# Last stage of an attention, MoE and FFN kernel: chunks of the FFN started ahead of its loop and gated inside the MoE's last tile

**Trace summary.** The page is one execution under the profiler, slowest core; times in us unless marked ns, Lnnn a source line. Parts: engine busy times, 40 slices in busy tenths (PEclk is TensorE's granted clock), DMA queues, the critical chain, the costliest instruction groups (busy, mean ns, idle before and its releaser), DMA issues.

```text
span 1115.8 us, 18740 instructions
## 1 busy us (share of the span) xinstructions
PE 1100.6 (99%) x5952; PEld 942.0 (84%) x5953; DVE 424.8 (38%) x1089; ACT 377.8 (34%) x781; POOL 326.1 (29%) x441
## 2 busy tenths in 40 slices
PE   9999999999999999999999999999999999999998
PEld 9999999987888888888878888888888888888887
DVE  5566666685122233212264223223223222322222
ACT  3666666643222233222344222222222222222222
POOL 8888888645641212212121001001001001000100
PEclk9999999999999999999999999999999999999999
DMA  9999999237111133211142001001001000000101
GB/s 222 217 258 236 239 229 229 72 124 264 38 47 47 47 108 127 75 47 38 38 147 89 20 1 56 19 0 47 27 1 47 19 9 28 9 0 1 38 1 38
DMA packets 57392, 92.04 MB, mean 82 GB/s; under 512 B 7936, under 2 KB 32768, under 8 KB 57344
## 3 DMA queue, kind: packets, MB, share of 16 engines
q1 hardware_dynamic: 51584, 72.56, 24.3%
q0 software_dynamic: 5760, 18.89, 4.8%
HBM read 72.02 MB, written 19.41 MB: 82 GB/s over the span
## 4 chain that ended last, share of the span: by engine, by line
PE 91%; DVE 4%; ACT 2%; issue 2%; DMA 1%; ACTq 0%; DVEq 0%; POOL 0%; SPq 0%; POOLq 0%
PE psum L981 8%; PE psum L982 8%; PE psum L983 8%; PE psum L972 8%; PE psum L974 8%; PE psum L973 8%; PE psum L789 5%; PE psum L938 4%; PE psum L940 4%; PE psum L913 4%; PE psum L915 4%; PE psum L914 4%; PE psum L939 4%; PE psum L764 2%; PE psum L925 2%
## 5 line engine op out<-in xcount | busy, mean ns | idle before, releaser
L1643 DVE TENSOR_TENSOR g<-psum,g 128x512 f32<-128x512 f32 x96 | 66.3, 691 | 295.0 <-ACT g L1176 295.0
L1176 ACT ACTIVATE g<-psum 128x512 f32<-128x512 f32 x96 | 57.4, 598 | 307.5 <-PE psum L974 304.0
L972 PE MATMUL psum<-x2T,win_hi 128*128 (+1 forms) x384 | 149.6, 390 | 2.3 <-DVE g L1643 2.3
L981 PE MATMUL psum<-w_hi,gT_hi 128*128 128x512 f32 x384 | 151.3, 394 | 0.0
L983 PE MATMUL psum<-w_hi,gT_lo 128*128 128x512 f32 x384 | 149.6, 390 | 0.0
L982 PE MATMUL psum<-w_lo,gT_hi 128*128 128x512 f32 x384 | 149.6, 389 | 0.0
L974 PE MATMUL psum<-x2T,win_lo 128*128 (+1 forms) x384 | 149.5, 389 | 0.0
L973 PE MATMUL psum<-x2T,win_hi 128*128 (+1 forms) x384 | 149.4, 389 | 0.0
L721 POOL DMA_INDIRECT out<-o_out,out_rows x20 | 21.5, 1075 | 412.6 <-ACT o_out L1189 408.1
L789 PE MATMUL psum<-v_sb,pT 128*128 128x73 f32 x704 | 105.9, 269 | 2.4 <-DVE pT L1397 1.2
L1385 DVE CUSTOM_DVE_ANT_0 s_msk<-psum,mask_sb 128x260 f32<-128x260 f32 (+1 forms) x192 | 75.0, 403 | 70.6 <-PE psum L753 38.2
(11 more groups left out here) (229 smaller groups left out, 1988.5 us busy)
## 6 DMA issues: line engine op xcount, KB each, us to landing
qk_raw<-qkT SPq DMA_DIRECT2D x64, 384.0 KB, 8.2
stage<-w SPq DMA_DIRECT2D x12, 1024.0 KB, 6.8
x<-y_rows SPq DMA_DIRECT2D x24, 256.5 KB, 2.7
vT_sb<-vT SPq DMA_DIRECT2D x16, 384.0 KB, 9.4
v_sb<-vP SPq DMA_DIRECT2D x16, 384.0 KB
x_rows<-x_sb SPq DMA_DIRECT2D x16, 384.0 KB, 5.7
win_raw<-w_in SPq DMA_DIRECT2D x16, 256.0 KB, 10.3
stage<-w_out SPq DMA_DIRECT2D x4, 1024.0 KB, 6.6
```

What stands on the lines that cost most here:

```text
L972: pe.matmul(bank, wh, hi, start=(c == 0), stop=False)
L981: pe.matmul(psum[:, OB[t], :], gh, hi, start=(f == 0), stop=False)
L1643: dve.tensor_tensor(g32[:, f % 2, :], psum[:, FB[f % 2], :], g32[:, f % 2, :], ALU.mult)\
```

**Starting point.**

- time, median of 3 (lowest to highest): 1119.03 us (1118.63 to 1119.1)
- the profiled execution: its time, its span: 1117.76 us, 1115.8 us
- TensorE matmul busy: 1100.6 us, 99% of the span
- granted TensorE clock: 0.998
- VectorE, ScalarE, GpSimd busy: 38%, 34%, 29%
- TensorE busy from 560 to 588 us: 25.40 of 28.00 us
- TensorE busy from 588 to 600, and from 600 to 1100 us: 12.00 of 12.00, 500.00 of 500.00 us
- gate product on VectorE (L1643), mean: 0.691 us
- sigmoid (L1176) and rounding of a chunk (L1180) on ScalarE, mean: 0.598 us, 0.620 us

**Task.**

```python
def _moe_ref(x, modality_id, w_gate, modality_bias, w1, w2):      # (..., D = 512, E = 8, F = 1024)
    logits = x @ w_gate + modality_bias[modality_id]
    e_idx = np.argmax(logits, axis=1)
    ...
    for e in range(E):
        mask = e_idx == e
        h = np.maximum(x[mask] @ w1[e], 0.0)
        out[mask] = gate_w[mask, None] * (h @ w2[e])

def _moe2_ref(x, w_in, w_out):                                    # 3072 x 512, 512 x 2048, 2048 x 512
    h = x @ w_in
    g = h * (1.0 / (1.0 + np.exp(-1.702 * h)))
    return g @ w_out
```

**Patch.**

`LEAD` is 4: `ffn_up` of chunks 2 and 3 and `ffn_down` of chunks 0 and 1 of group 0 stand ahead of the loop over groups, and the loop body begins at chunk 4 and ends with chunk 3 of the next group. `TURN_AFTER` is two chunks later. `gate_chunk` is cut in two on ScalarE (`sigmoid`, `round_chunk`) and on VectorE (`gate_product`, `chunk_low`). For chunks 0 and 1 the sigmoid and the product stand ahead of the first quarter of w_out and of the last tile's `gated`; the rounding, the low part and the other three quarters follow later. The waits of ScalarE for the last down projection and of TensorE for the last `gated` go.

```diff
--- before.py
+++ after.py
@@ -64,6 +64,7 @@
     F2C = F2 // P
     GT = BANK // P
     GROUPS = NTILE // GT
+    LEAD = 4
     YW = DM + 1
     EARLY = N - BANK
     SCALE = 1.0 / float(np.sqrt(D))
@@ -357,7 +358,7 @@
 
         OB, FB, X2B = (2, 3, 4, 5), (0, 1), (6, 7)
 
-        TURN_AFTER = {3 + 2 * t: t for t in range(GT)}
+        TURN_AFTER = {5 + 2 * t: t for t in range(GT)}
 
         block = ctx.enter_context(nc.Block())
 
@@ -1007,15 +1008,16 @@
             ffn_up(0, 0)
             ffn_up(0, 1)
             down(last + 1, run_of(last + 1))
-            pe.wait_ge(y_moved, last + 2 + PRIMED)
-            pe.sem_inc(waited_pe, 1)
+            for f in range(2, LEAD):
+                ffn_up(0, f)
+                ffn_down(0, f - 2)
             with pe.Fori(0, GROUPS - 1) as g:
-                for f in range(2, F2C + 2):
+                for f in range(LEAD, F2C + LEAD):
                     ffn_up(g + f // F2C, f % F2C)
                     if f in TURN_AFTER:
                         turn_x2(g + 1, TURN_AFTER[f])
-                    ffn_down(g, f - 2)
-            for f in range(2, F2C):
+                    ffn_down(g + (f - 2) // F2C, (f - 2) % F2C)
+            for f in range(LEAD, F2C):
                 ffn_up(GROUPS - 1, f)
                 if f - 2 < F2C - 4:
                     ffn_down(GROUPS - 1, f - 2)
@@ -1169,15 +1171,22 @@
                 act.copy(view[:, :, t * P:(t + 1) * P], psum[:, X2B[t % 2], :].rearrange("p (c k) -> p c k", c=CH))\
                    .then_inc(x2T_high, 1)
 
-            def gate_chunk(g, f):
+            def sigmoid(g, f):
                 n = g * F2C + f
                 act.wait_ge(f_ready, n + 1)
                 act.wait_ge(gT_split, n + (G_FREE - 1))
                 act.activation(g32[:, f % 2, :], psum[:, FB[f % 2], :], ACT.Sigmoid, scale=1.702)\
                    .then_inc(sig_ready, 1)
+
+            def round_chunk(g, f):
+                n = g * F2C + f
                 act.wait_ge(g_ready, n + (1 + G_FREE))
                 act.wait_ge(gT_used, n + (GT_FREE - 3))
                 act.copy(gT_hi[:, f % 4, :], g32[:, f % 2, :]).then_inc(gT_high, 1)
+
+            def gate_chunk(g, f):
+                sigmoid(g, f)
+                round_chunk(g, f)
 
             def move_out(g):
                 for t in range(0, GT, 2):
@@ -1197,21 +1206,23 @@
             x2_high(0, 3)
             hT_highs(last + 1)
             w2_highs(last + 1)
+            sigmoid(0, 0)
+            sigmoid(0, 1)
             wout_highs(0)
+            round_chunk(0, 0)
+            round_chunk(0, 1)
             wout_highs(1)
-
-            act.wait_ge(y_ready, last + 2)
-            gate_chunk(0, 0)
-            gate_chunk(0, 1)
-            wout_highs(2)
-            wout_highs(3)
+            for f in range(2, LEAD):
+                gate_chunk(0, f)
+                wout_highs(f)
             with act.Fori(0, GROUPS - 1) as g:
-                for f in range(2, F2C + 2):
+                for f in range(LEAD, F2C + LEAD):
                     gate_chunk(g + f // F2C, f % F2C)
                     if f in TURN_AFTER:
                         x2_high(g + 1, TURN_AFTER[f])
-                move_out(g)
-            for f in range(2, F2C):
+                    if f == F2C + 1:
+                        move_out(g)
+            for f in range(LEAD, F2C):
                 gate_chunk(GROUPS - 1, f)
             move_out(GROUPS - 1)
 
@@ -1636,15 +1647,23 @@
                                   .rearrange("p (c k) -> p c k", c=CH),
                                   hi[:, :, t * P:(t + 1) * P].bitcast(F32), ALU.subtract).then_inc(x2T_split, 1)
 
-            def gate_chunk(g, f):
+            def gate_product(g, f):
 
                 n = g * F2C + f
                 dve.wait_ge(sig_ready, n + 1)
                 dve.tensor_tensor(g32[:, f % 2, :], psum[:, FB[f % 2], :], g32[:, f % 2, :], ALU.mult)\
                    .then_inc(g_ready, 1)
+
+            def chunk_low(g, f):
+
+                n = g * F2C + f
                 dve.wait_ge(gT_high, n + 1)
                 dve.tensor_tensor(gT_lo[:, f % 4, :], g32[:, f % 2, :], gT_hi[:, f % 4, :].bitcast(F32),
                                   ALU.subtract).then_inc(gT_split, 1)
+
+            def gate_chunk(g, f):
+                gate_product(g, f)
+                chunk_low(g, f)
 
             def move_out(g):
                 for t in range(1, GT, 2):
@@ -1662,20 +1681,24 @@
             gated(last)
             hT_lows(last + 1)
             w2_lows(last + 1)
+            gate_product(0, 0)
+            gate_product(0, 1)
             wout_lows(0)
+            gated(last + 1)
+            chunk_low(0, 0)
+            chunk_low(0, 1)
             wout_lows(1)
-            gated(last + 1)
-            gate_chunk(0, 0)
-            gate_chunk(0, 1)
-            wout_lows(2)
-            wout_lows(3)
+            for f in range(2, LEAD):
+                gate_chunk(0, f)
+                wout_lows(f)
             with dve.Fori(0, GROUPS - 1) as g:
-                for f in range(2, F2C + 2):
+                for f in range(LEAD, F2C + LEAD):
                     gate_chunk(g + f // F2C, f % F2C)
                     if f in TURN_AFTER:
                         x2_low(g + 1, TURN_AFTER[f])
-                move_out(g)
-            for f in range(2, F2C):
+                    if f == F2C + 1:
+                        move_out(g)
+            for f in range(LEAD, F2C):
                 gate_chunk(GROUPS - 1, f)
             move_out(GROUPS - 1)
```

**Estimate beforehand.** TensorE, busy 99% of the span, was taken to bound the kernel. Closing its gap at the seam, 2.44 us and about 0.1 for the slower first matmul, was to win 2.5 us: 1116.6 us, range 1115.9 to 1118.6.

**After the run.** New time over old: 0.9967, so close to no change.

| | before | after |
|---|---|---|
| median of 10 runs (lowest to highest) | 1118.67 us (1117.64 to 1120.52) | 1115.60 us (1114.97 to 1116.13) |
| profiled execution: time, span | 1117.76, 1115.8 us | 1115.81, 1113.9 us |
| first matmul of the MoE's last down projection | 578.02 us | 578.65 us |
| from there to the end of the span | 537.78 us | 535.25 us |

The ratio is 0.9967, interval 0.9959 to 0.9976: faster by 0.33%, or 3.7 us by the ratio and 3.1 us by the medians. The last row takes away what happened ahead of the seam, where the two profiled executions differ by 0.63 us the other way.

What follows compares the result with a forecast made beforehand.

Steps and rivals of the forecast that it cites:

- The gap: At the seam, TensorE's wait between matmul starts at 583.37 and 586.04 closes; chunk 2 starts at about 583.6.
- a slower restart: At the seam, the first matmul after a pause is slower; avoiding that was to win about 0.1 us.
- the start of the sum: Whole kernel before the change, taken as 1119.03 us, from which the forecast gain was subtracted.
- the term for the gap: Chunk 2's start at the seam, 586.04 less 583.60, 2.44, and about 0.1 for the slower first matmul: 2.5 us.
- The later turns: Behind the seam, turns moved by two chunks give nothing more; TensorE, already continuous from 588 to 1100, pays the same.
- The rival that w_out's work between chunks 2 and 3 or the new loop entry would open waits: Behind chunk 0, fresh waits of over 2.5 us; end near 1120.5 us; chance 0.06 of slower by over 0.2%.

**Why the prediction missed, though the gap closed as forecast.**

**The gap.** The forecast was that TensorE's idle gap between the last down projection and chunk 2 would close from 2.67 to 0.23 us, and that this with a slower restart was worth 2.5 us. In the profiles it was worth 2.53: from the first matmul of that down projection to the end the kernel took 537.78 us before and 535.25 us after. This is the main cause of the measured gain: sigmoid and product of chunks 0 and 1 run during the last down projection, so the bank is free when it ends. With this early gating and turns (the transposes of the next group's rows) two chunks later alone, the loop as before, the kernel took 1115.42 us, and 1115.60 us with the whole change. Two parts carry it. With TensorE's wait for the last tile's scaling put back alone, there was a pause of 1.03 us, and that part of the trace took 536.58 us. With two quarters of w_out instead of one ahead of the scaling it was 536.19 us.

**The size, the step that put the time outside the range.** The prediction was 1116.6 us, within 1115.9 to 1118.6, and the median came out at 1115.60. Of that 1.0 us, 0.36 is the start of the sum: it took 1119.03 us for the kernel before, and measured again beside the change that kernel took 1118.67 us. Most of the rest is the term for the gap: 2.5 us in the sum, 3.07 us by the medians (3.7 by the ratio, whose interval begins at 2.7). The profiles account for 2.53 of it, and where the other 0.5 us lies is open. Two things on record are large enough.

The first is TensorE's clock. The sum priced the gap at its own length at full clock. In a profile of a kernel with a pause of 2.12 us at the seam, matmuls behind it ran 0.43 us apart for some 3.4 us, at a granted clock of 0.50, and the part from the down projection to the end was 1.55 us longer than before. With the pause lengthened to 5.37 us, that part grew by 5.16 us for 3.09 us of pause, the other 2.07 in matmuls at half the clock. A slow stretch was in one of four profiles with the pause of 2.1 to 2.3 us, and in none of five with a pause of 1.2 us or less. One in four at 1.6 us would be 0.4 us on average, which would bring 2.5 to about 2.9. How often it happens in the kernel before was not counted, and both of its own profiles lack it. The two levels that these spacings show are those of the page TensorE: Matmul & The Clock Gate of the Trainium skill, section Part 1: The HAM clock gate, which names 1.2 and 2.4 GHz as the two states of the clock gate.

The second is the stretch ahead of the seam, where the code is the same in all these kernels. The first matmul of the last down projection stood between 577.31 and 579.17 us in ten profiles, and at 578.02 and 579.17 in the two of the kernel before. The sum had no term for this, and the range left 0.7 us below 1116.6 for it and the clock together. Whether it averages out between ten runs of each kernel was not measured.

**The later turns, a step that failed without moving the forecast.** The prediction said that the later order gives nothing more and that the moved turns cost TensorE the same. It is true that alone they bring nothing (ratio 0.9997, 537.84 us from the down projection to the end). But with the gap closed and the turns left where they were, TensorE waited 1.19 us for the load of group 1's rows, and the same part took 536.59 us instead of 535.30. That is half of the gain. The forecast looked only at the wait in the gap; the next one, with 1.6 us to spare, was a chain through the scatter of the last tile and a load, and an earlier restart of 2.4 us overran it. That the time did not show this is luck: the change had moved the turns too.

**The rest.** The rival that w_out's work between chunks 2 and 3 or the new loop entry would open waits did not come: matmuls run on 0.23 us apart through the entry at 595.11 us. With four chunks ahead of the loop and the later turns, but the gating and TensorE's wait as before, the kernel took 1118.36 us against 1118.49: they bring nothing by themselves.

**What to carry to other kernels.**

Before a gap of the bounding engine is closed, look at what it hid: list the next waits behind it with their slack (here 1.6 us at a load behind a scatter), since all that stands later moves up by the gap. In a pipeline's seam, take the work that frees a bank ahead of bulk preparation such as weight splitting, and ahead of the first consumer do only as much of the bulk as it needs: a quarter of w_out more there cost 0.94 us. Spreading the other two quarters between chunks brought nothing here (1115.60 us, and 1115.42 with both in one piece). The length of a gap is not its worth: with the turns left in place, closing 2.44 us of it brought 1.19 us from there to the end, and a pause made 3.09 us longer cost 5.16.

**What the runs showed of the hardware.**

- Behind a pause of 2.12 us the granted clock fell to half (0.50 from 586.7 to 590.1 us), though not at once: the first six matmuls after it were 0.23 us apart, the following eight 0.43. After a pause of 5.37 us the first matmul was already slow.
- The same pause in the same place was without it in three other profiles (2.28, 2.28 and 2.25 us).
